# Second mixture of a delta-rule and two-expert-layer kernel: tiles 2 to 6 computed from two scaled float16 pieces per operand instead of two float32r pieces

## The edit

Tile 1 is computed as it was. For tiles 2 to 6 every operand is split in two float16 pieces instead of two float32r pieces, after scaling by a power of two: one scale for each weight, one for each token row. During tile 1 VectorE seeks the largest magnitude of both weights in twelve pieces of 128x1024, TensorE turns and spreads the result with one transpose and one small matmul, GpSimd adds the float32r pieces of `w_in` back together in six pieces, and ScalarE and VectorE make the float16 pieces in twelve pieces each (the second halves in the first half of tile 2). For each tile from the second on, VectorE seeks the rows' maxima and GpSimd scales the rows before they are transposed. The relu takes a constant scale, and the drain of the output multiplies by the rows' scale. The loop over tiles is unrolled. The float16 weights lie over the places of weights no longer in use, and the transposes of tile 2's rows move from steps 5, 7, 9 to 11, 12, 14, those of the later tiles to 7, 9, 11.

```diff
--- before.py
+++ after.py
...
+R_MASK = R_THR + MORE
+R_END = R_MASK + 1
...
+    out[:, R_MASK] = 255 << 23
     return out
+SMALLEST = 2.0 ** -112
+HIDDEN = 2.0 ** -62
+UNSCALE = 2.0 ** 31
+EXPONENTS = float(268 << 23)
+TURNED = [(11, 12, 14)] + [(7, 9, 11)] * (NC - 1)
+IN, OUT = 0, 1
...
+        tops, both = sb("tops", [P, 12]), sb("both", [P, 2])
+        exponent, top2, diag2 = sb("exponent", [P, 1], I32), sb("top2", [P, 2]), sb("diag2", [P, 2])
+        w_unit, w_scale, w_back = sb("w_unit", [P, 2]), sb("w_scale", [P, 2]), sb("w_back", [P, 2])
+        row_top, row_unit, row_scale = (sb(x, [P, 2, 4]) for x in ("row_top", "row_unit", "row_scale"))
+        row_back, out_scale = sb("row_back", [P, 2, 4]), sb("out_scale", [P, 2, 4])
+        xh16, xl16 = sb("xh16", [P, 2, 3, 512], F16), sb("xl16", [P, 2, 3, 512], F16)
+        def over(name, dt, at):
+            return nc.alloc_sbuf_tensor_at(name, [P, 4 * HALF // mybir.dt.size(dt)], dt, offset=at)[:]
+        hh16, hl16 = (nc.alloc_sbuf_tensor_at(x, [P, 4, 1024], F16, offset=at) for x, at in zip(("hh16", "hl16"), h_at))
+        w_in_hi_at, w_in_lo_at = places
+        half_bytes = 4 * HALF
+        homes = [(over("w_in16_a", F16, w_in_lo_at), over("w_out16_a", F16, w_in_hi_at)),
+                 (over("w_in16_b", F16, w_in_hi_at + half_bytes), over("w_out16_b", F16, w_in_lo_at + half_bytes))]
+        plain = [(over("w_in_whole", F32, w_in_hi_at), raw[:, 0]), (raw[:, 0], raw[:, 1])]
...
-        def tiles(eng, tile):
-            tile(0, 0, 0)
-            with eng.Fori(0, (NC - 2) // 2) as j:
-                tile(2 * j + 1, 1, j + 1)
-                tile(2 * j + 2, 0, j + 1)
-            tile(NC - 1, 1, NC // 2)
+        def w16(part, which, half):
+            return homes[half][which][:, part * HALF:(part + 1) * HALF]
+        def nth(which, half, chunk):
+            return 3 * (2 * half + which) + chunk + 1
+        def third(chunk):
+            return slice(1024 * chunk, 1024 * (chunk + 1))
+        def rows_of(par):
+            return rows_in[:, par, 0:4 * DM].rearrange("p (i d) -> p i d", i=4)
...
+            def scale_rows(t):
+                pool.wait_ge(row_scales, t)
+                pool.tensor_tensor(rows_of(t % 2), rows_of(t % 2),
+                                   row_scale[:, t % 2].unsqueeze(2).broadcast_to([P, 4, DM]), ALU.mult)\
+                    .then_inc(rows_scaled, 1)
+            def whole(half, chunk):
+                pool.tensor_tensor(plain[half][IN][:, third(chunk)], w_hi[0][:, half, third(chunk)].bitcast(F32),
+                                   w_lo[0][:, half, third(chunk)].bitcast(F32), ALU.add).then_inc(w_summed, 1)
+            pool.wait_ge(both_ready, 1)
+            pool.wait_ge(m_h_full, 8)
+            for c in range(3):
+                whole(0, c)
+            scale_rows(1)
+            pool.wait_ge(w16_lo_ready, 6)
+            for c in range(3):
+                whole(1, c)
+            for t in range(2, NC):
+                scale_rows(t)
...
-            def t_hi(t, kd, par):
+            def t_hi(t, kd):
                 act.wait_ge(m_t_full, 3 * t + kd + 1)
-                act.activation(xh[:, par, kd], tb[(3 * par + kd) % 2][:], ACT.Copy).then_inc(m_t_hi, 1)
+                x = xh[:, 0, kd] if t == 0 else xh16[:, t % 2, kd]
+                act.activation(x, tb[(3 * t + kd) % 2][:], ACT.Copy).then_inc(m_t_hi, 1)
             for kd in range(3):
-                t_hi(0, kd, 0)
+                t_hi(0, kd)
+            def high_part(which, half, chunk):
+                if which == IN:
+                    act.wait_ge(w_summed, 3 * (half + 1))
+                elif half == 0:
+                    act.wait_ge(w16_lo_ready, 3)
+                act.activation(w16(0, which, half)[:, third(chunk)], plain[half][which][:, third(chunk)], ACT.Copy,
+                               scale=w_scale[:, which:which + 1]).then_inc(w16_hi_ready, 1)
+            HIGH = {9: ((IN, 0, 0), (IN, 0, 1)), 10: ((IN, 0, 2),), 12: ((OUT, 0, 0), (OUT, 0, 1)), 13: ((OUT, 0, 2),),
+                    18: ((IN, 1, 0), (IN, 1, 1)), 19: ((IN, 1, 2),), 20: ((OUT, 1, 0), (OUT, 1, 1)), 21: ((OUT, 1, 2),)}
...
+                    act.activation(relu[:, f % 2], hb[f % 2][:], ACT.Relu, scale=HIDDEN if t else 1.0).then_inc(m_relu, 1)
                     act.wait_ge(m_sqr, n + 1)
-                    act.activation(hh[:, f % 4], sqr[:, f % 2], ACT.Copy).then_inc(m_hi, 1)
-                    if f == 1 and not (isinstance(t, int) and t == 0):
+                    act.activation(hh16[:, f % 4, 0:512] if t else hh[:, f % 4], sqr[:, f % 2], ACT.Copy).then_inc(m_hi, 1)
+                    if f == 1 and t > 0:
                         drain(t - 1)
-                    if f in (5, 7, 9) and not (isinstance(t, int) and t == NC - 1):
-                        t_hi(t + 1, (f - 5) // 2, 1 - par)
-            tiles(act, tile)
+                    if f in TURNED[t] and t < NC - 1:
+                        t_hi(t + 1, TURNED[t].index(f))
+                    if n == 9:
+                        act.wait_ge(scales_ready, 1)
+                    for part in HIGH.get(n, ()):
+                        high_part(*part)
...
+            def largest(out, in_):
+                return dve.tensor_reduce(out, in_, AX_X, ALU.max, apply_absolute_value=True)
+            def unit(out, top, n):
+                chain(dve.tensor_scalar(top, top, SMALLEST, None, ALU.max))
+                chain(dve.tensor_tensor(out.bitcast(I32), top.bitcast(I32),
+                                        exponent[0:n].broadcast_to(list(top.shape)),
+                                        ALU.bitwise_and))
+            def scale_of(out, of):
+                chain(dve.tensor_scalar(out.bitcast(I32), of.bitcast(I32), -1.0, EXPONENTS, ALU.mult, ALU.add))
+            def w_search(n):
+                w = w_hi[n // 6][:, n % 6 // 3, third(n % 3)]
+                last = largest(tops[:, n:n + 1], w.bitcast(F32))
+                if n == 11:
+                    chain(last)
+            def of_rows(t):
+                par = t % 2
+                dve.wait_ge(x2_in[par], 16 * (t // 2 + 1))
+                chain(largest(row_top[:, par], rows_of(par)))
+                unit(row_unit[:, par], row_top[:, par], P)
+                dve.tensor_scalar(row_back[:, par], row_unit[:, par], 2.0 ** -14, None, ALU.mult)
+                dve.tensor_scalar(row_scale[:, par].bitcast(I32), row_unit[:, par].bitcast(I32), -1.0, EXPONENTS,
+                                  ALU.mult, ALU.add).then_inc(row_scales, 1)
+            def of_outputs(t):
+                par = t % 2
+                chain(dve.tensor_scalar(row_back[:, par], row_back[:, par], w_back[:, IN:IN + 1], UNSCALE,
+                                        ALU.mult, ALU.mult))
+                if t > 2:
+                    dve.wait_ge(m_drained[0], 2 * (t - 1))
+                chain(dve.scalar_tensor_tensor(out=out_scale[:, par], in0=row_back[:, par],
+                                               scalar=w_back[:, OUT:OUT + 1], in1=row_back[:, par],
+                                               op0=ALU.mult, op1=ALU.mult))
+            def low_part(which, half, chunk):
+                dve.wait_ge(w16_hi_ready, nth(which, half, chunk))
+                dve.scalar_tensor_tensor(out=w16(1, which, half)[:, third(chunk)], in0=plain[half][which][:, third(chunk)],
+                                         scalar=w_scale[:, which:which + 1], in1=w16(0, which, half)[:, third(chunk)],
+                                         op0=ALU.mult, op1=ALU.subtract).then_inc(w16_lo_ready, 1)
...
+            SEARCH = {0: (0,), 1: (1,), 2: (2, 3), 3: (4, 5), 4: (6, 7), 5: (8, 9), 6: (10, 11)}
+            LOW = {10: ((IN, 0, 0), (IN, 0, 1)), 11: ((IN, 0, 2),), 13: ((OUT, 0, 0),), 14: ((OUT, 0, 1),), 15: ((OUT, 0, 2),),
+                   19: ((IN, 1, 0),), 20: ((IN, 1, 1),), 21: ((IN, 1, 2),),
+                   22: ((OUT, 1, 0),), 23: ((OUT, 1, 1),), 24: ((OUT, 1, 2),)}
+            def weights16(n):
+                for piece in SEARCH.get(n, ()):
+                    w_search(piece)
+                if n == 6:
+                    for which in (IN, OUT):
+                        last = dve.tensor_reduce(both[:, which:which + 1], tops[:, 6 * which:6 * which + 6], AX_X, ALU.max)
+                    last.then_inc(both_ready, 1)
+                if n == 7:
+                    dve.wait_ge(both_turned, 1)
+                    chain(dve.tensor_reduce(top2[0:2, 0:1], tb[1][0:2, 0:P], AX_X, ALU.max))
+                    unit(top2[0:2, 1:2], top2[0:2, 0:1], 2)
+                    dve.tensor_scalar(diag2[0:2], rc[0:2, R_ID:R_ID + 2], top2[0:2, 1:2], None, ALU.mult).then_inc(units_ready, 1)
+                if n == 8:
+                    dve.wait_ge(units_spread, 1)
+                    chain(dve.tensor_copy(w_unit[:], tb[0][:, 0:2]))
+                    chain(dve.tensor_scalar(w_back[:], w_unit[:], 2.0 ** -14, None, ALU.mult))
```

(170 more changed lines are left out.)

## What the kernel has to compute

```python
def reference(**kwargs):
    ...
    attn_out = _attn_ref(**attn_kwargs)                  # 4 x 8 heads, 768 tokens, 48 wide
    x = np.ascontiguousarray(attn_out.transpose(0, 2, 1, 3)).reshape(B * S, H * D)   # 3072 x 384
    x = _moe_ref(x=x, **moe_kwargs)
    return _moe2_ref(x=x, **moe2_kwargs)

def _moe2_ref(x, w_in, w_out):                           # w_in 384 x 2048, w_out 2048 x 384
    h = np.maximum(x @ w_in, 0.0)
    return (h * h @ w_out).astype(np.float32)
```

## The kernel as it stood

| | |
|---|---|
| time, median of 3 runs | 964.65 us (963.89 to 965.44) |
| time of the profiled execution | 965.13 us |
| its span in the trace | 963.4 us, granted TensorE clock 0.996 |
| TensorE matmul busy, whole span | 933.9 us (97%) |
| VectorE / ScalarE / GpSimd busy, whole span | 496.7 / 445.0 / 316.2 us |
| stretch 632 to 698 us (about one tile): TensorE / VectorE / ScalarE / GpSimd busy | 66.00 / 24.46 / 21.98 / 0.00 us |
| chain of waits, share of `acc` L1535 and `h` L1519 | 21% and 21% |

### Profiler output for the unedited kernel

One profiled execution on the slowest core, in us unless ns is written; L12 is line 12 of the kernel. 1 busy time (PEld: TensorE's weight loads), 2 busy tenths in 40 slices (PEclk: granted clock), 3 DMA queues, 4 the chain that ended last, 5 costly groups with the idle time before them and its releaser, 6 DMA issues.

```text
span 963.4 us, 27643 instructions
## 1 busy us (share of the span) xinstructions
PE 933.9 (97%) x11714; PEld 838.7 (87%) x11715; DVE 496.7 (52%) x994; ACT 445.0 (46%) x803; POOL 316.2 (33%) x305
## 2 busy tenths in 40 slices
PE   8999999999999997999999899999999999999998
PEld 4889888888888874999999698999989999999897
DVE  5666767678677653454645633333333343343332
ACT  5666666666665660455455333333333333332322
POOL 6456567566667653366465300000000000000000
PEclk9999999999999999999999999999999999999999
DMA  7343443544332311265665600010100200100200
GB/s 211 111 118 100 117 121 99 182 125 145 118 98 81 99 42 32 78 225 179 220 241 186 213 1 1 32 35 1 66 1 1 65 0 0 65 0 0 66 1 33
DMA packets 39224, 84.47 MB, mean 88 GB/s; under 512 B 9656, under 2 KB 29786, under 8 KB 36816
## 3 DMA queue, kind: packets, MB, share of 16 engines
q1 hardware_dynamic: 36176, 77.89, 25.9%
q0 software_dynamic: 2944, 5.05, 1.5%
HBM read 67.16 MB, written 17.42 MB: 88 GB/s over the span
## 4 chain that ended last, share of the span: by engine, by line
PE 90%; DVE 5%; DMA 2%; issue 1%; ACT 1%; POOL 1%; DVEq 0%; POOLq 0%
PE acc L1535 21%; PE h L1519 21%; PE h L1433 7%; PE acc L1447 7%; PE bX L812 4%; PE bX L829 3%; PE bU L833 3%; PE mb L886 3%; PE yb L902 3%; PE yb L895 3%; PE kb L923 3%; PE gB L852 2%; PE gA L852 2%; DVE X L658 2%; PE mb L910 2%; PE zb L873 2%
## 5 line engine op out<-in xcount | busy, mean ns | idle before, releaser
L1396 DVE SCALAR_TENSOR_TENSOR sqr<-h,relu 128x512 f32<-128x512 f32 x96 | 66.4, 692 | 183.7 <-ACT relu L1283 183.7
L1283 ACT ACTIVATE relu<-h 128x512 f32<-128x512 f32 x96 | 57.3, 597 | 191.8 <-PE h L1519 191.6
L1535 PE MATMUL acc<-w_hi,hl 128*128 128x384 f32 x384 | 129.7, 338 | 0.0
L1535 PE MATMUL acc<-w_hi,hh 128*128 128x384 f32 x384 | 129.6, 337 | 0.0
L1535 PE MATMUL acc<-w_lo,hh 128*128 128x384 f32 x384 | 129.1, 336 | 0.0
L658 DVE TENSOR_TENSOR X<-bX,cst 128x512 f16<-128x512 f32 x120 | 82.6, 689 | 89.8 <-PE bX L812 85.5
L1519 PE MATMUL h<-xh,w_hi 128*128 128x512 f32 x288 | 115.1, 400 | 0.0
L1519 PE MATMUL h<-xh,w_lo 128*128 128x512 f32 x288 | 114.0, 396 | 0.0
L1519 PE MATMUL h<-xl,w_hi 128*128 128x512 f32 x288 | 113.8, 395 | 0.0
L1399 DVE TENSOR_TENSOR hl<-sqr,hh 128x512 fp32r<-128x512 f32 x96 | 66.5, 692 | 67.1 <-ACT hh L1285 67.1
L1285 ACT ACTIVATE hh<-sqr 128x512 fp32r<-128x512 f32 x96 | 60.8, 633 | 73.1 <-DVE sqr L1396 73.1
(11 more groups left out here) (167 smaller groups left out, 1982.4 us busy)
## 6 DMA issues: line engine op xcount, KB each, us to landing
raw<-wts SPq DMA_DIRECT2D x18, 1536.0 KB, 6.8
kq<-kqT SPq DMA_DIRECT2D x24, 448.0 KB, 4.1
R<-kv SPq DMA_DIRECT2D x24, 384.0 KB, 4.3
x_rows<-xs SPq DMA_DIRECT2D x48, 192.0 KB, 4.4
rows_in<-x_rows SPq DMA_DIRECT2D x8, 768.0 KB, 4.6
kn<-k_rows SPq DMA_DIRECT2D x24, 192.0 KB, 2.6
out<-rows_out SPq DMA_DIRECT2D x24, 192.0 KB, 1.9
raw_w<-first_w SPq DMA_DIRECT2D x24, 128.0 KB, 3.5
```

The costliest lines, as they stand in the source:

```text
L1283: act.activation(relu[:, f % 2], hb[f % 2][:], ACT.Relu).then_inc(m_relu, 1)
L1396: dve.scalar_tensor_tensor(out=sqr[:, f % 2], in0=hb[f % 2][:], scalar=0.0, in1=relu[:, f % 2], op0=ALU.max, op1=ALU.mult).then_inc(m_sqr, 1)
L1535: last = pe.matmul(acc[sub][:, 0:DM], h[:, f % 4, sub * P:(sub + 1) * P], w[1][:, f // 8].rearrange("p (f d) -> p f d", f=8)[:, f % 8], st ...
```

## Measured

The kernel now needs 1.3% less time.

| | before | after |
|---|---|---|
| time, median of 4 runs | 964.5 us (963.89 to 965.44) | 952.74 us (949.71 to 956.08) |
| time and span of the profiled execution | 965.13 / 963.4 us | 949.71 / 947.9 us |
| first matmul of tile 1 to first of tile 2 | 547.9 to 612.7: 64.8 us | 546.7 to 620.3: 73.6 us |
| first matmul of tile 2 to the end | 350.7 us | 327.6 us |

The ratio is 0.9867 (95% interval 0.9841 to 0.9893): 1.3% faster, where 2.3% had been forecast, and the median lies above the range. The second mixture as a whole went from 415.5 to 401.2 us, 14.3 us less. Tiles 2 to 6 gave 23.1 us and tile 1 took 8.8 of them back.

A forecast was written before the change was run, and what follows sets the result against it. TensorE was taken to bound this part, its matmuls running back to back. From 964.65 us, 25 us saved by shorter steps and 2.5 us added in tile 1 gave about 942 us, range 936 to 950 us.

The forecast's parts named there:

- The gain of a step: TensorE's matmuls in float16: a step takes 3.89 us instead of 4.20, 0.31 us less, about 25 us over 80 steps.
- what tile 1 pays: Tile 1: VectorE falls about 2 us behind, TensorE waits about 1 us each for maxima and scales; 2.5 us in all.
- The term for the searches: VectorE in tile 1: two searches of 128x1024 add about 2.5 us, making 4.6 us against a step of 4.2.
- The strongest rival: Distance between matmuls unchanged with differing weights, tile 1 stalls some 4 us: about 969 us; slower by over 0.2% at 0.04.

## Review

### Why the prediction was right in direction and wrong in size

The main cause of the outcome: float16 matmuls gave the gain that was forecast, and GpSimd's adds, set over a chain of small VectorE operations that TensorE waits for, took about a third of it away. With the adds started 3 us later, and nothing else changed, the kernel took 942.6 us (0.9796 of the kernel before, 95% interval 0.9749 to 0.9843), against 952.7 us as changed (0.9867, 0.9841 to 0.9893). The intervals just touch, so the size is taken from the traces: the second mixture takes 394.1, 401.2 and 415.5 us with the adds later, as changed and before, so the collision and what followed it cost 7.1 of 21.4 us. The parts add up: 4.8 us of wait for the diagonal (the two weights' scales as a 2x2 matrix, which a small matmul spreads over the partitions), 1.5 us of lower clock behind it, 0.8 us of wait for the drain of tile 1. The forecast was 942 us.

- **The gain of a step was right.** It was worked out from float16 matmuls elsewhere in the kernel: 0.216 us from start to start at 512 columns against 0.233 in float32r. The step went from 4.20 to 3.89 us (1.94 for nine matmuls, 1.95 for twelve). The Trainium skill (TensorE: Matmul & The Clock Gate, "Wait — 56ns, not 53.3ns?") gives the number of columns divided by 2.4 GHz plus about 2.5 ns as the distance at full clock, 215.7 ns at 512 columns; the trace agrees with 0.216 us. Tiles 2 to 6 took 23.1 us less instead of 25: 1.1 us of the difference is a wait for the drain of tile 1. VectorE came to the drain late, since a low piece under GpSimd's second three adds took 1.90 us; with fills in their place the wait was gone. The other 0.8 us stays open.
- **The mis-sized term was what tile 1 pays.** The prediction had VectorE fall about 2 us behind by the searches and TensorE wait about 1 us for the maxima and 1 us for the scales, 2.5 us in all. The first wait was right: 1.3 us, and gone with half of each search. The second was 5.2 us, and tile 1 grew by 8.8 us. The term for the searches was sound (two took 2.34 us, 2.5 forecast). The prediction added up VectorE's work alone, at the durations of the kernel before, where GpSimd has no work in this part, and gave GpSimd's adds no effect on it. That is the step that failed.
- **What it missed is a collision of two engines.** While GpSimd's adds of 2.33 to 2.79 us ran, the low piece of a hidden block took 1.79 us, an and_ on two elements 1.80 us and a product on two by two 2.27 us, instead of 0.69, 0.15 and 0.22 us: 4.8 us more, which is what TensorE's wait had in excess. Started later, the adds stretched other operations and TensorE's wait fell from 5.2 to 0.4 us; replaced by fills, which only write (w_in is then left out of tiles 2 to 6), they left the low piece at 0.69 and the and_ at 0.15 us; replaced by copies of 1.04 us, they stretched both again, the and_ up to the end of a copy. With the adds later, tile 1 grew by 2.5 us over the kernel before, which is the forecast term.
- The Trainium skill (SBUF — State Buffer, "Who interferes with whom") says that VectorE's second SBUF read goes through a port that GpSimd also uses, that this port is under an exclusive lock, and that an instruction which only writes on GpSimd does not collide with a two-input one of VectorE. The runs with adds, copies and fills agree on all three. The lock holds GpSimd as well: the add that started while a low piece was at work took 2.79 us instead of 2.40 and 2.33, and the copy 1.50 instead of 1.04. The Trainium skill also lists there `tensor_scalar` among the operations that can take both ports with one input, which bears on `w_scale` (2.33 us instead of 0.17 under an add); why a `tensor_scalar` on 2x1 elements was not stretched (0.14 us under an add) no run here separates.
- **The clock added its share.** TensorE did nothing for 5.2 us, and the granted clock then fell from full (2.4 GHz) to half (0.68 in 584 to 588 us, 0.89 in 588 to 592). The next twelve matmuls took 3.59 us and the two small ones before them 0.58; with filler matmuls in the wait the clock stayed full, they took 2.28 and 0.38 us, 1.5 us less, and the second mixture was 1.3 us shorter. With a wait of 3.4 us (half of each search) the low clock lasted longer and cost 3.0 us.
- **The strongest rival was rightly held unlikely.** It said that float16 would not shorten the distance when the weights differ each time. They differ each time here, and the distance fell. Its other half, that tile 1 stalls by some 4 us on VectorE and GpSimd, was nearer to the 8.8 us measured than the 2.5 us of the forecast, though still half of it.
- **About 3 us are in no trace.** The profiled execution took 949.7 us, the median 952.7 us. The slower of the four runs have the lower mean clock (949.7, 950.9, 954.6 and 956.1 us at 0.994, 0.994, 0.991 and 0.986), and runs of the kernel before spread over 962.0 to 968.2 us in the later comparison, so these microseconds are likely not the change's. Two traces show where such differences can arise: the second mixture begins at 546.9 us with the adds later and at 550.8 us with fills, though both kernels do the same up to there. With fills the granted clock was 0.53 and 0.61 in 238 to 242 and 242 to 246 us, in the delta-rule part, where the other had 1.00, and 2.6 us of the 3.9 are there by 260 us; in 380 to 400 us, where the expert part begins, it was 0.74 against 0.83. What sets the clock there stays open.

### What to carry to other kernels

Before moving work to an idle engine, look at the critical small operations of its neighbour at that moment: a two-microsecond GpSimd instruction that reads SBUF turns a 0.15 us VectorE operation with two SBUF operands into one of up to its own length. A chain of n such operations under GpSimd's instructions can wait for n of them: here three operations, 4.8 us. Start such bulk work behind the chain that TensorE waits for, not in front of it. And price a wait of TensorE with what the clock does after it: 5.2 us of waiting cost 6.7 us here.

### What the runs showed of the hardware that was not expected

- GpSimd and VectorE: a VectorE operation with two SBUF operands is held until GpSimd's instruction ends when that reads SBUF (adds of 2.33 to 2.79 us, copies of 1.04 us), not when it only fills (0.95 us). A product of 2x2 elements took 0.30 us at the end of the last fill and 0.22 us with GpSimd idle. GpSimd's scaling of the rows (2.75 us a tile), which every one of these kernels keeps, stretches a low piece in tile 1 as well, to 2.08 us; TensorE waits for none of it.
- The clock can fall behind little idleness: with copies in place of adds, TensorE waited 1.3 us and 1.5 us in neighbouring steps, the granted clock was 0.55 in 582 to 584 us, and the next twelve matmuls took 3.72 us instead of 2.11. With waits of 1.3 and 0.4 us (adds later) they took 2.28 us.
- Matmuls with float16 operands take 7 to 8% less time than with float32r ones at the same shape and full clock: 0.216 against 0.233 us at 512 columns, and 1.95 against 2.11 us for twelve matmuls of 384 columns. A weight load of 128x128 is recorded with 98 ns instead of 188 ns; in both cases it runs beside the matmuls, and TensorE waits for neither.
